# The first expert layer's tiles turned by VectorE in 32x32 blocks and exchanged through memory, instead of by TensorE

## What was changed

For all units but the last of each block (the last two of the last block), `turn` and the copy are gone. VectorE transposes the kept tile within 32x32 blocks (`turn_blocks`) into a staging place; when both tiles of a unit are there, one DMA writes the 512 KB to memory, and four DMAs, each to 32 partitions, read it back with the partition groups exchanged, in runs of 1 KB, into one of four places. `parts` runs on pairs of units instead of fours, at fixed points, and reads its moving operand as runs of 32 elements. These DMAs are issued by the same queue as the loads of w1, about four units behind the load: the write with one piece, the four reads with the next. `h` goes round five PSUM banks instead of three, the turned tiles that remain reuse the bank of their own `h`, and the slots are 36 instead of 38. Where the weights of the tail are put is shifted accordingly.

```diff
-    SLOTS_H = 38
-    TURNED = COLS + 1
-    G_AT = [5, 9, 17, 25]
+    SLOTS_H = 36
+    FIRST_SLOT = 24
+    BANKS = 5
+    STAGED = 2
+    MOVED_AT = [4, 5, 2, 3]
+    QP = P // COLS
+    MOVES = COLS
+    PAIRS_H = UNITS // 2
+    PARTS_AT = [4 * r + 8 for r in range(PAIRS_H - 1)] + [BLOCKS[0] * UNITS + 1]
+    MOVE_BEHIND = 8
+    G_AT = [5, 8, 16, 24]
...
+    def by_turning(v):
+
+        b, u = v // UNITS, v % UNITS
+        return u >= (UNITS - 1 if b + 1 < NB else UNITS - 2)
...
-        h_t = sb("h_t", [P, TURNED, FB, BT])
+        h_t = sb("h_t", [P, STAGED + len(MOVED_AT), FB, BT])
...
-        h_ps = [ring[0][:, 0, :], ring[0][:, 1, :], ring[1][:, 0, :]]
+        h_ps = [ring[0][:, 0, :], ring[0][:, 1, :], ring[1][:, 0, :], ring[2][:, 0, :], ring[2][:, 1, :]]
...
+            def move(v, half):
+
+                if half == 0:
+                    sp.wait_ge(staged_made, tiles_staged(BLOCKS[0] * v + 1))
+                    was = staged_before(v)
+                    if was is not None:
+                        sp.wait_ge(moved[was % len(MOVED_AT)], 16 * MOVES * place_uses(was))
+                    sp.dma_start(turned_far[v % STAGED].rearrange("a i c n -> (a i) c n"), staged(v)).then_inc(staged_out[v % STAGED], 16)
+                else:
+                    sp.wait_ge(staged_out[v % STAGED], 16 * staged_uses(v))
+                    if v >= len(MOVED_AT):
+                        sp.wait_ge(z_made, pairs_made(v - len(MOVED_AT)))
+                    for c in range(COLS):
+                        sp.dma_start(moved_place(v)[QP * c:QP * (c + 1), :, :], turned_far[v % STAGED][:, :, c, :].rearrange("a i n -> i a n")).then_inc(moved[v % len(MOVED_AT)], 16)
...
             for p in range(RAWS, W1_PIECES):
                 load_w1(p)
+                if p >= MOVE_BEHIND and not by_turning((p - MOVE_BEHIND) // 2):
+                    move((p - MOVE_BEHIND) // 2, p % 2)
...
+            load_unit(len(EARLY_AT))
+            for v in range((W1_PIECES - MOVE_BEHIND) // 2, UNITS * NB - 2):
+                for half in range(2):
+                    move(v, half)
+            for k in [6, 7, 5] + list(range(8, UNITS)):
...
-                if n >= 3:
-                    pe.wait_ge(h_kept, n - 2)
+                if n >= BANKS:
+                    pe.wait_ge(h_kept, n - BANKS + 1)
+                    if by_turning(tile_unit(n - BANKS)):
+                        pe.wait_ge(t_kept, tiles_turned(n - BANKS))
+                elif n >= 3:
+                    pe.wait_ge(w2_phi_kept, QUADS)
...
             def turn(n):
-                if n < 2:
-                    pe.wait_ge(w2_phi_kept, QUADS)
-                else:
-                    pe.wait_ge(t_kept, n - 1)
                 pe.wait_ge(h_kept, n + 1)
                 for j in range(FB):
-                    last = pe.transpose(t_ps[n % 2][:, j * P:(j + 1) * P], h_slot(n)[:, j * P:(j + 1) * P], ident[:, :])
+                    last = pe.transpose(h_ps[n % BANKS][:, j * P:(j + 1) * P], h_slot(n)[:, j * P:(j + 1) * P], ident[:, :])
                 last.then_inc(t_made, 1)
...
-            def parts(b, quad):
-
-                m = BLOCKS[b] * P
-                units = range(COLS * quad, COLS * (quad + 1))
-                if quad == 0 and b >= 1:
+            def parts(b, pair):
+
+                if pair == 0 and b >= 1:
                     pe.wait_ge(z_kept, b)
-                for u in units:
-                    pe.wait_ge(t_kept, unit_tiles(b, u))
+                for u in (2 * pair, 2 * pair + 1):
+                    v = global_unit(b, u)
+                    if by_turning(v):
+                        pe.wait_ge(t_kept, tiles_turned(BLOCKS[b] * v + 1))
+                    else:
+                        pe.wait_ge(moved[v % len(MOVED_AT)], 16 * MOVES * place_uses(v))
+                    by_block = moved_place(v).rearrange("p a (t j i) -> p j t a i", t=TMAX, j=FB)
                     for j in range(FB):
-                        last = pe.matmul(z_ps[SLOTS * j:SLOTS * (j + 1), 0:m], w2_phi[:, u, j, :], h_t[:, global_unit(b, u) % TURNED, j, 0:m],
+                        last = pe.matmul(z_ps[SLOTS * j:SLOTS * (j + 1), 0:BT].rearrange("p (t a i) -> p t a i", t=TMAX, a=COLS), w2_phi[:, u, j, :], by_block[:, j, :, :, :],
                                          start=(u == 0), stop=(u == UNITS - 1))
                 last.then_inc(z_made, 1)
...
-                if n >= 1:
+                if n >= 1 and by_turning(tile_unit(n - 1)):
                     turn(n - 1)
                 b, u, i = place_of(n)
                 at = n - N0[b]
-                if n >= 2:
-                    pb, pu, pi = place_of(n - 2)
-                    if pu % COLS == COLS - 1 and pi == BLOCKS[pb] - 1:
-                        parts(pb, pu // COLS)
+                if at in PARTS_AT:
+                    parts(b, PARTS_AT.index(at))
+                if b >= 1 and at + UNITS * BLOCKS[b] in PARTS_AT:
+                    parts(b - 1, PARTS_AT.index(at + UNITS * BLOCKS[b]))
...
+                late = b >= 1 and at in (4, 5)
+                if not late:
+                    keep(n)
...
+            def turn_blocks(n):
+
+                b, u, i = place_of(n)
+                v = global_unit(b, u)
+                dve.wait_ge(h_kept, n + 1)
+                was = staged_before(v)
+                if i == 0 and was is not None:
+                    dve.wait_ge(staged_out[was % STAGED], 16 * staged_uses(was))
+                dve.transpose(staged(v)[:, :, i * P:(i + 1) * P].rearrange("p c (j i) -> p c j i", j=FB),
+                              h_slot(n).rearrange("p (j c i) -> p c j i", j=FB, c=COLS)).then_inc(staged_made, 1)
...
+            def put_down(n):
+                if by_turning(tile_unit(n)):
+                    keep_turned(n)
+                else:
+                    turn_blocks(n)
...
+        turned_far = [nc.dram_tensor(f"turned_far{i}", (4, P // 4, 4, 256), F32).ap() for i in range(2)]
```

More of the change, by code:

```diff
@@ L648, in tokens_of, with mixtures @@
     return out
-def mixtures(nc, w1, w2, s_w1, s_w2, out, ident, xraw, wring, gate, phi_sb, gate_made, phi_in, w2_in, w2_turned, w2_kept, ring, spare, spare_in, c_far):
+def mixtures(nc, w1, w2, s_w1, s_w2, out, ident, xraw, wring, gate, phi_sb, gate_made, phi_in, w2_in, w2_turned, w2_kept, ring, spare, spare_in, c_far, turned_far):
     BLOCKS = [2] * (TT // 2)
@@ L692, in global_unit, with tile_unit, tiles_turned, tiles_staged @@
         return UNITS * b + u
+    def by_turning(v):
+        b, u = v // UNITS, v % UNITS
+        return u >= (UNITS - 1 if b + 1 < NB else UNITS - 2)
+    def tile_unit(n):
+        b, u, _ = place_of(n)
+        return global_unit(b, u)
+    def tiles_turned(n):
+        return sum(1 for t in range(n + 1) if by_turning(tile_unit(t)))
+    def tiles_staged(n):
+        return n + 1 - tiles_turned(n)
+    def place_uses(v):
+        return sum(1 for x in range(v + 1) if x % len(MOVED_AT) == v % len(MOVED_AT) and not by_turning(x))
+    def staged_uses(v):
+        return sum(1 for x in range(v + 1) if x % STAGED == v % STAGED and not by_turning(x))
+    def staged_before(v):
+        was = [x for x in range(v) if x % STAGED == v % STAGED and not by_turning(x)]
+        return was[-1] if was else None
+    def pairs_made(v):
+        return PAIRS_H * (v // UNITS) + v % UNITS // 2 + 1
     def quad_before(n):
@@ L747, in mixtures @@
         TURNED_W2 = len(w2_t)
-        wp_sb = hring[:, 8, :]
+        wp_sb = h_t[:, 5, 0:2, :].rearrange("p j n -> p (j n)")
         ones = d_t[:, 0:P]
@@ L752, in mixtures, with slot_of, staged, moved_place @@
         nat, c_e = phi_sb[:, 0:TMAX, :], phi_sb[:, TMAX:2 * TMAX, :]
+        def slot_of(n):
+            return (n + FIRST_SLOT) % SLOTS_H
+        def staged(v):
+            return h_t[:, v % STAGED, :, :]
+        def moved_place(v):
+            return h_t[:, MOVED_AT[v % len(MOVED_AT)], :, :]
         def h_slot(n):
-            i = n % SLOTS_H
+            i = slot_of(n)
             return wring[:, i, :] if i < LOW else hring[:, i - LOW, :]
@@ L818, in mixtures @@
         inv_step = sem("inv_step")
+        staged_made = sem("staged_made")
+        moved = [sem(f"moved{i}") for i in range(len(MOVED_AT))]
+        staged_out = [sem(f"staged_out{i}") for i in range(STAGED)]
         gt_made = sem("gt_made")
@@ L842, in last_user @@
         def last_user(i, m=4):
-            tiles = [max(n for n in range(TILES) if n % SLOTS_H == j) for j in range(i, i + m)]
+            tiles = [max(n for n in range(TILES) if slot_of(n) == j) for j in range(i, i + m)]
             return max(QUADS * place_of(n)[0] + place_of(n)[1] // COLS + 1 for n in tiles)
@@ L857, in split_place, with whole_units @@
             return t.bitcast(F32)
+        def whole_units(i):
+            return h_t[:, i:i + 2, :, :].rearrange("p r j n -> p (r j n)").rearrange("p (k n) -> p k n", k=DK)
         def unit_rows(i):
@@ L877, in mixtures @@
```

(77 more changed lines are left out.)

1 line of the change is left out of this document (added).

## What the kernel has to compute

```python
# attention: q, k, v of (4, 8, 1152, 64); its output is x, (2304, 512)
# first mixture, E = 8 experts, dense, with balanced weights P:
logits = x @ w_gate; P = np.exp(logits - logits.max())
for _ in range(8):
    P /= P.sum(1, keepdims=True) + 1e-09
    P /= P.sum(0, keepdims=True) + 1e-09
    P *= N / E
for e in range(E):
    h = np.maximum(x @ w1[e], 0.0)          # (2304, 1024)
    out += P[:, e:e + 1] * (h @ w2[e])
# second mixture, soft, 32 slots, on y = out:
logits = y @ phi                            # (2304, 32)
d = softmax of logits over the tokens; c = softmax over the slots
slot_input = d.T @ y                        # (32, 512)
h = np.maximum(slot_input[e] @ s_w1[e], 0.0); slot_out[e] = h @ s_w2[e]
return c @ slot_out
```

## Baseline

| | |
|---|---|
| time, median of 3 runs | 1734.15 us (1733.41 to 1735.55) |
| span of the profiled execution | 1731.6 us |
| TensorE busy | 1701.5 us (98%) |
| VectorE busy | 995.9 us (58%) |
| ScalarE busy | 774.5 us (45%) |
| GpSimd busy | 417.8 us (24%) |
| data moved by DMA | 260.42 MB, mean 150 GB/s |
| `hidden`'s matmuls, L1156 | 791.4 + 450.4 us busy |
| `turn`'s transposes from `wring`, L1166 | 130.4 us busy, 872 of them, 272 ns each |
| VectorE's copies to `h_t`, L1518 | 199.2 us busy, 288 of them, 692 ns each |

### Its profile

The page is one execution under the profiler, slowest core; times in us unless marked ns, Lnnn a source line. Parts: engine busy times, 40 slices in busy tenths (PEclk is TensorE's granted clock), DMA queues, the critical chain, the costliest instruction groups (busy, mean ns, idle before and its releaser), DMA issues.

```text
span 1731.6 us, 32143 instructions
## 1 busy us (share of the span) xinstructions
PE 1701.5 (98%) x13421; PEld 1312.5 (76%) x13421; DVE 995.9 (58%) x1275; ACT 774.5 (45%) x1150; POOL 417.8 (24%) x319
## 2 busy tenths in 40 slices
PE   9999999999999999999999999999999999999967
PEld 7888888888867877777777777777777777777535
DVE  6777777777754555555555555565555555555301
ACT  4455444444456444444444444454444444444101
POOL 4888888888810000000000000000000000000000
PEclk9999999999999999999999999999999999999998
DMA  9631322222035444443443434344444434464998
GB/s 285 164 83 43 83 43 70 56 45 54 15 127 204 157 149 143 146 148 136 146 149 132 151 134 149 135 146 137 147 146 137 152 132 150 159 217 145 409 428 362
DMA packets 158383, 260.42 MB, mean 150 GB/s; under 512 B 46672, under 2 KB 66000, under 8 KB 154064
## 3 DMA queue, kind: packets, MB, share of 16 engines
q1 hardware_dynamic: 158240, 258.37, 44.3%
HBM read 252.71 MB, written 10.88 MB: 152 GB/s over the span
## 4 chain that ended last, share of the span: by engine, by line
PE 67%; DMA 3%; DVE 0%; ACT 0%; issue 0%; SPq 0%
PE ring L1156 47%; PE ring L1166 7%; PE ring L1178 4%; PE ring L1213 4%; DMA wring<-in_moe_w_dram 3%; PE ring L1068 1%; PE ring L1079 1%; PE ring L1274 1%; PE ring L1352 0%; PE ring L1189 0%; ACT hring L1377 0%; PE ring L1297 0%; PE ring L1329 0%; PE ring L1205 0%; PE ring L1191 0%; PE ring L1324 0%
## 5 line engine op out<-in xcount | busy, mean ns | idle before, releaser
L1156 PE MATMUL ring<-w_hi,x_split 128*128 128x512 f32 x2304 | 791.4, 405 | 0.0
L1156 PEld LDWEIGHTS ring<-w_hi,x_split 128*128 128x128 f32 x2304 | 433.2, 188 | 111.3 <-issue 25.5
L1156 PE MATMUL ring<-w_lo,x_split 128*128 128x512 f32 x1152 | 450.4, 391 | 0.0
L1476 DVE TENSOR_TENSOR w_lo<-w_raw,w_hi 128x1024 fp32r<-128x1024 f32 x288 | 356.7, 1239 | 149.3 <-ACT w_hi L1370 149.3
L1416 ACT ACTIVATE wring<-ring,pw 128x512 f32<-128x512 f32 x218 | 149.8, 687 | 419.9 <-PE ring L1156 419.9
L1518 DVE COPY h_t<-ring 128x512 f32<-128x512 f32 x288 | 199.2, 692 | 235.5 <-PE ring L1166 235.5
L613 POOL TENSOR_TENSOR acc<-acc,pt 128x576 f32<-128x576 f32 x210 | 297.3, 1416 | 28.1
L1370 ACT ACTIVATE w_hi<-w_raw 128x1024 fp32r<-128x1024 f32 x288 | 302.1, 1049 | 0.0
L1648 POOL TENSOR_TENSOR x_split<-xraw,x_split 128x512 fp32r<-128x512 f32 (+1 forms) x20 | 23.5, 1183 | 971.9 <-ACT x_split L1362 971.9
L535 DVE TENSOR_REDUCE neg_part<-ring 116x2 f32<-116x768 f32 (+1 forms) x240 | 229.4, 958 | 44.3 <-PE ring L316 24.9
L1156 PEld LDWEIGHTS ring<-w_lo,x_split 128*128 128x128 f32 x1152 | 217.8, 189 | 37.8
(11 more groups left out here) (208 smaller groups left out, 1667.0 us busy)
## 6 DMA issues: line engine op xcount, KB each, us to landing
w_raw<-in_moe_w_dram SPq DMA_DIRECT2D x288, 512.0 KB, 3.6
wring<-in_moe_w_dram SPq DMA_DIRECT2D x18, 1024.0 KB, 7.4
wring<-in_moe_w_dram SPq DMA_DIRECT2D x6, 2048.0 KB, 14.9
xraw<-in_moe_w_dram SPq DMA_DIRECT2D x6, 2048.0 KB, 19.6
q_raw<-in_q_dram SPq DMA_DIRECT2D x32, 288.0 KB, 5.7
v_raw<-in_v_dram SPq DMA_DIRECT2D x16, 576.0 KB, 4.6
k_raw<-in_k_dram SPq DMA_DIRECT2D x30, 288.0 KB, 7.2
hring<-in_moe_w_dram SPq DMA_DIRECT2D x3, 2048.0 KB, 22.4
```

Of the source, the lines that this page charges most:

```text
L1156: last = pe.matmul(h_ps[n % 3][:, :], a[:, k, toks], w[:, k, :], start=(k == 0 and m == 0), stop=(k == DK - 1 and m == 2))
L1476: dve.tensor_tensor(w1_lo[v % 2][:, 2 * c:2 * c + 2, :], w1_raw[:, 2 * (p % RAWS):2 * (p % RAWS) + 2, :], w1_hi[v % 2][:, 2 * c:2 * c + 2, ...
```

## Timing with the edit

Run time went up by 12.9%.

| | before | after |
|---|---|---|
| median | 1734.77 us | 1959.85 us (1951.46 to 1965.48, 4 runs) |
| ratio | | 1.129, 95% interval 1.1265 to 1.1324 |
| span of the profiled execution | 1731.6 us | 1960.7 us |

What follows compares the result with a forecast made beforehand. The prediction took TensorE to bound the blocks, with DMA traffic just fitting and the tail limited by DMA. 1734 - 120 (transposes) + 6 (pairs) + 12 (last block and tail) + 10 (late weights) = 1642 us, range 1608 to 1700 us.

Steps and rivals of the forecast that it cites:

- TensorE sets the pace and loses 120 us, less 6 us for shares by pairs: In the blocks, 268 of 288 tiles lose their transposes at 0.45 us each, 120 us; shares by pairs cost 6 us.
- Traffic of 2.1 MB in 6.6 us is a share of 0.93 and fits: Per unit, 0.52 MB written and 0.52 MB read join 1.05 MB loaded: 318 GB/s of about 340, barely fitting.
- 10 for waits elsewhere: Outside the last block and tail, TensorE's waits on late weights were charged 10 us.
- Delays of a few us are covered by the three places for raw pieces: In the blocks, the three places for raw pieces were to absorb DMA delays of a few us.
- Slower if short runs move only 270 GB/s, about 1790 us: Short runs and the queue's wait for each write hold back w1: 7.8 us a unit, not 7.4; slower had chance 0.09.
- 12 us back in the last block and the tail: Tail weights already load in the last block and DMA limits the tail, so 12 us of the gain was given back.

## Looking back

### Why the prediction was wrong

The forecast was 1642 us and the kernel took 1960. **The main cause: the way through memory is a chain of waits in series. In the queue that also loads w1, one turn of it (the write, its landing, the four reads behind it, the loads) took 8.7 us, where TensorE needs 6.6 us for a unit; and the reads, when they could be issued, came too late for the matmuls that use them.** The kernel without any move took 1625.6 us; taking the write's landing out of the queue gave 110 us of the difference back, and issuing the reads earlier another 153. The steps from the time before to the time after, each the difference of two kernels (those between 1625.6 and 1850.3 us were run once each, and the sizes hold for this order of steps):

| kernel | us | step |
|---|---|---|
| before | 1735.6 | |
| transposes off TensorE, nothing moved | 1625.6 | -110 |
| all traffic, reads from a fixed place, so not tied to the write, and issued two pieces of w1 ahead | 1697.3 | +72, engines full |
| same traffic, reads at the changed kernel's place | 1850.3 | +153, reads late |
| the changed kernel: the queue also waits for each write to land | 1959.9 | +110, ring in the queue |

- *TensorE sets the pace and loses 120 us, less 6 us for shares by pairs.* Right: without the moves the kernel is 110 us faster than before. VectorE's 32x32 transposes took 705 ns a tile, where its copies took 692.
- *Traffic of 2.1 MB in 6.6 us is a share of 0.93 and fits.* Too low in size. It was worked out from the loads of w1 alone, 141 GB/s at a share of 0.41, which is 340 for full engines. The changed kernel moved 228 GB/s at 0.71, which is 321; by that its traffic would need an estimated share of 0.99 at TensorE's pace. With the reads from a fixed place and early, full engines moved 293 GB/s, so 7.2 us a unit, and the kernel stood 72 us above the one without moves, where the sum had 10 for waits elsewhere. What the real reads would cost in this way is not shown.
- *Delays of a few us are covered by the three places for raw pieces.* This is the step that failed. It looked at w1 alone. The values on their way through memory have no such reserve: reads are issued only when the stream of w1 has come round to them, in one turn of the trace 1.2 us before the matmuls with w2 @ phi that use them began, and TensorE then stood still for 3.79 us. Over the whole kernel it waited 224.7 us for reads. Issuing the reads two pieces earlier took the time from 1850 to 1697 us with every byte kept (both with reads from a fixed place). And the landing of a write, 6.3 us, was never set against the unit's 6.6 us: with it come 1.74 us of issues, a load and the next write, all in one line, 8.7 us in all. Either of two edits that take this wait away gave 1850 us: the reads put behind the next unit's write (which also came one piece earlier, with four buffers in memory), or taken from a fixed tensor. Write and reads one piece earlier with the wait kept gave 1921 us, so it is not the earlier write. VectorE has its share in the chain: it waited 138.0 us between 600 and 1600 us for one of two staging places; no run parts this from the rest.
- *Slower if short runs move only 270 GB/s, about 1790 us.* It named the queue that waits for each write, but priced it only as bandwidth. In the slow kernel the engines were at a share of 0.71; it was latency in series. As the Trainium skill says ("DMA: Bandwidth & Descriptors", "Two DMAs through the same engine are not ordered"), the issuer must wait for the first DMA's semaphore before it issues one that reads what the first wrote. That wait is therefore needed; what can be chosen is what stands behind it.
- *12 us back in the last block and the tail.* The tail moved 405 GB/s where it had moved 394, and with the writes but without the reads the whole kernel was at 1637 us, so little of this was seen; it does not matter beside the rest.
- The stalls also cost clock, which the sum did not have: the mean granted clock in the blocks fell from 1.00 to 0.90, that is, TensorE spent part of the time at 1.2 instead of 2.4 GHz after standing still for reads, and the matmuls with the kept tiles took 825 ns on average instead of 594. Against the kernel without moves, TensorE's three large groups of matmuls (the same number of each) were busy 122 us longer (1472.5 us against 1350.3 us). Together with the 224.7 us of waits that is about the 334 us by which the two kernels differ. How much of the 122 us the end would have lost anyway is not shown, since faster matmuls would have waited longer for the same reads; it is inside the 153 and 110 us.

The idea itself holds if used in part. With seven units of each block through memory, the other nine turned by TensorE, and the reads one piece behind their write, the kernel took 1691.7 us, 2.4% faster than before, with TensorE busy 200.00 of 200 us. With eleven units it took 1712.2 us; there the writes took 6.0 us to land and w1 came late.

### What to carry to other kernels

Before work is moved from a busy engine to a round trip through memory, lay the trip's steps end to end (issue, landing, issue, landing) and compare them twice: with the time between making and use, and, for each queue that waits within the trip, with the period in which it must come round. A DMA share under 1 says nothing about either. If the trip does not fit for all of the work, send the part that does: here seven units of sixteen gained 2.4%, where all but one lost 13%.

### What the runs showed of the hardware

- How much of the engines a byte takes is not set by its run length alone. For full engines (GB/s divided by the share, an estimate), with the reads in four DMAs of 1 KB runs: 321 when each stands right behind the landing of its own write (228 at 0.71), 296 when it stands one unit later beside the next write (246 at 0.83), 285 when it comes from a fixed part of w1 (248 at 0.87). In the order of the 296, one DMA of 128 partitions in runs of 4 KB gave 354 (276 at 0.78). The Trainium skill ("DMA: Bandwidth & Descriptors", "Specifications") gives 512 B as the smallest transfer for line rate. Number of DMAs and partitions per DMA changed with the run length here, so these runs neither bear that out nor refute it; what makes the difference is not shown.
- Landing depends on what else is under way: a load of w1 of 512 KB landed in a median of 3.2 us without the moves, 4.2 us beside the writes alone, 5.6 us in the changed kernel and 7.3 us with the engines full.
- GpSimd issued a DMA in 0.56 us, against 0.41 to 0.44 us in SyncE's queue. With its DMAs the core moved 219 GB/s at a share of 0.73, against 228 at 0.71: no more for the same share. The Trainium skill ("DMA: Bandwidth & Descriptors", "Issuing engines are not separate DMA queues") says that DMAs of all issuers run on the same 16 engines; the trace agrees as far as it goes, but the engines were not full in either kernel.
